# Keeping the attention output's planes on chip until the twelfth tile, and a gate with its weights stationary in four quarters

**Trace summary.** The page is one execution under the profiler, slowest core; times in us unless marked ns, Lnnn a source line. Parts: engine busy times, 40 slices in busy tenths (PEclk is TensorE's granted clock), DMA queues, the critical chain, the costliest instruction groups (busy, mean ns, idle before and its releaser), DMA issues.

```text
span 1180.4 us, 22142 instructions
## 1 busy us (share of the span) xinstructions
PE 1133.9 (96%) x6683; PEld 956.3 (81%) x6684; DVE 585.2 (50%) x685; ACT 378.8 (32%) x511; POOL 410.4 (35%) x397
## 2 busy tenths in 40 slices
PE   7998879999999999999999999699999999999998
PEld 7987858888888888888888888598888888888887
DVE  5777846557574665745647455443631323132120
ACT  3666124334353343443434334211111111111111
POOL 4442055526455363462745526422110202010000
PEclk9999799999999999999999999899999999999999
DMA  9886266957768586675786758632111201110001
GB/s 355 306 315 209 71 155 188 217 144 205 195 166 190 141 204 171 168 190 144 196 198 169 195 126 190 163 95 62 45 54 36 63 36 54 54 36 18 18 9 63
DMA packets 215956, 165.71 MB, mean 140 GB/s; under 512 B 178048, under 2 KB 179712, under 8 KB 215872
## 3 DMA queue, kind: packets, MB, share of 16 engines
q1 hardware_dynamic: 190192, 86.56, 27.8%
q0 software_dynamic: 18032, 62.66, 19.5%
q10 hardware_dynamic: 7680, 15.73, 3.5%
HBM read 95.19 MB, written 28.31 MB: 105 GB/s over the span
## 4 chain that ended last, share of the span: by engine, by line
PE 82%; DMA 2%; issue 1%; DVE 1%; POOL 1%; ACT 0%; ACTq 0%; POOLq 0%; SPq 0%; DVEq 0%
PE A_ps L1206 8%; PE A_ps L1208 8%; PE A_ps L1207 8%; PE H_ps L1206 8%; PE Y_ps L1206 8%; PE Y_ps L1208 8%; PE Y_ps L1207 8%; PE H_ps L1207 8%; PE H_ps L1208 8%; DMA hTp<-hp 2%; PE C_ps L1206 1%; PE X_ps L1206 1%; PE C_ps L1207 1%; PE X_ps L1207 1%; PE X_ps L1208 1%; PE C_ps L1208 1%
## 5 line engine op out<-in xcount | busy, mean ns | idle before, releaser
L473 POOL TENSOR_TENSOR wL<-raw,wH 128x1024 f32 (+1 forms) x68 | 175.0, 2574 | 132.4 <-ACT wH L676 122.2
L1206 PE MATMUL H_ps<-wH,xTH 128*128 (+1 forms) x424 | 168.3, 397 | 8.9 <-DVE xTL L966 5.3
L1206 PE MATMUL A_ps<-x2TH,wH 128*128 128x512 f32 (+1 forms) x456 | 174.8, 383 | 1.4 <-DVE x2TL L1037 1.4
L978 DVE COPY hc<-hTp 128x2048 uint16<-128x2048 uint16 x55 | 109.6, 1994 | 129.1 <-DMA hTp<-hp 129.1
L1208 PE MATMUL A_ps<-x2TH,wL 128*128 128x512 f32 (+1 forms) x456 | 172.6, 379 | 0.0
L1207 PE MATMUL A_ps<-x2TL,wH 128*128 128x512 f32 (+1 forms) x456 | 172.6, 378 | 0.0
L1206 PE MATMUL Y_ps<-wH,hTH 128*128 x424 | 166.2, 392 | 1.9 <-DVE hTL L983 1.9
L1208 PE MATMUL H_ps<-wH,xTL 128*128 (+1 forms) x424 | 166.7, 393 | 0.0
L1207 PE MATMUL H_ps<-wL,xTH 128*128 (+1 forms) x424 | 166.7, 393 | 0.0
L1207 PE MATMUL Y_ps<-wL,hTH 128*128 x424 | 166.0, 391 | 0.0
L1208 PE MATMUL Y_ps<-wH,hTL 128*128 x424 | 166.0, 391 | 0.0
(11 more groups left out here) (189 smaller groups left out, 1628.9 us busy)
## 6 DMA issues: line engine op xcount, KB each, us to landing
raw<-weights POOLq DMA_DIRECT2D x68, 512.0 KB, 4.6
y_rows<-ys ACTq DMA_DIRECT2D x53, 256.0 KB, 2.3
vS<-vW SPq DMA_DIRECT2D x24, 520.0 KB, 5.8
qs<-qT SPq DMA_DIRECT2D x24, 256.0 KB, 4.7
x_rows<-xp SPq DMA_DIRECT2D x24, 256.0 KB, 3.6
out<-raw SPq DMA_DIRECT2D x24, 256.0 KB, 2.0
kB<-kW SPq DMA_DIRECT2D x6, 892.0 KB, 8.9
raw<-weights SPq DMA_DIRECT2D x8, 512.0 KB, 3.7
```

What stands on the lines that cost most here:

```text
L473: pool.tensor_tensor(wL[:, bass.ds(at, CH)], raw[j][:], wH[:, bass.ds(at, CH)].bitcast(F32), ALU.subtract).then_inc(w_split, 1)
L978: dve.tensor_copy(hc[:].bitcast(U16).rearrange("p k (c two) -> p two k c", two=2), hTp[:].rearrange("p (two k) c -> p two k c", two=2)).th ...
L1206: mm(out_, xH, wH_, start=first, stop=False)
```

**Old kernel.**

| what | before |
| --- | --- |
| median of three runs | 1179.12 us |
| the profiled execution, its span | 1181.95 us, 1180.4 us |
| attention stage, first score to last gate | 6.2 to 114.1 us |
| TensorE busy (page) | 1133.9 us, 96% |
| TensorE busy from 30 to 60, and 60 to 90 us | 28.09 and 27.84 us |
| DMA share and rate from 0 to 30, 30 to 60, 60 to 90 us | 0.95, 354 GB/s; 0.86, 309 GB/s; 0.87, 306 GB/s |
| GpSimd's wait for queries (qD, line 443) from 30 to 100 us | 34.9 us, 17 times, longest 6.0 us |
| kB, qs, vS loads; x_rows stores | 892, 256, 520 KB; 256 KB each |

**Reference program.**

```python
# attention: q, k, v are (4, 8, 768, 64); chunks of 32 queries see 8 memory keys and up to 56 others
for c in range(nc):
    ...
    scores = scale * np.matmul(q_c, k_full.transpose(0, 1, 3, 2))
    a = softmax(scores)                      # last axis
    out[:, :, c_start:c_end] = np.matmul(a, v_full)
x = out.transpose(0, 2, 1, 3).reshape(3072, 512)
# experts
logits = x @ w_gate
noise_scale = np.log1p(np.exp(x @ w_noise))
noisy_logits = logits + noise_scale * noise
top2 = np.argpartition(-noisy_logits, 2, axis=1)[:, :2]
# each token: weighted sum of relu(x @ w1[e]) @ w2[e] over its two experts
# dense layer
h = np.maximum(np.maximum(x @ w1, x @ w2), x @ w3)
return h @ w_out
```

**Modification.** All 24 tiles' planes get a place of their own in SBUF, in the area in which the expert weights' high and low parts land later (`x_front` for 16 tiles, `x_last` for 8). The store of tile 0 is issued in step 12 of SyncE's loop, and one more in each step after it; those of tiles 12 to 19 come behind the loop and ahead of the first two loads of expert weights, the last four behind those. ScalarE's planes no longer wait for a store; its loop is written out. The engines that first write expert weights over the planes wait for the stores of the tiles concerned.

The keys of the next batch are loaded in four pieces, in steps 1 to 4 of a batch, in place of two halves in steps 1 and 2.

The gate of tiles 0 to 21 multiplies the other way round. Before, the transposed output (128 by 128) was stationary and 16 columns of gate weights were moved past it, for each of four blocks of the model dimension, summed in PSUM. Now a block's weights, padded with zeros to 32 columns, are stationary, the 128 tokens are moved, and the four blocks' partial logits land in four groups of 32 partitions. ScalarE copies these 128 by 128 values to SBUF, and a product with a 0/1 matrix of 16 columns sums the four quarters and turns them back, one step later. The last two tiles keep the old form.

```diff
+XG = U // 3
+XD = U // 2
...
-            def load_k(b, half):
+            def load_k(b, hp):
                 if b >= 2:
                     sp.wait_ge(scores, NT * (b - 1))
-                at = slice(half * HP // 2, (half + 1) * HP // 2)
-                sp.dma_start(kB[b % 2][:, at], kW[b, :, at]).then_inc(ld_k[b % 2], 16)
+                sp.dma_start(kB[b % 2][:, hp], kW[b, :, hp]).then_inc(ld_k[b % 2], 16)
...
-                if u % NT in (1, 2) and u // NT + 1 < B:
+                if 1 <= u % NT <= HP and u // NT + 1 < B:
                     load_k(u // NT + 1, u % NT - 1)
-                if 1 <= u < U - 2:
-                    store_x(u - 1, (u - 1) % 2)
+                if u >= XD:
+                    store_x(u - XD)
...
+            for u in range(U - XD, U - 4):
+                store_x(u)
             load_first(0)
             load_first(1)
-            for u in range(U - 3, U):
-                store_x(u, u % 2)
+            for u in range(U - 4, U):
+                store_x(u)
...
+            def lgT_copy(u, j, first=False):
+                act.wait_ge(gated4, u + 1)
+                if not first:
                     act.wait_ge(gated, u - 1)
-                act.copy(xTa[j][:], XT_ps[:]).then_inc(xta, 1)
+                act.copy(lgT[j][:], LG4).then_inc(lgT_ready, 1)
...
-            with act.Fori(0, U // 2 - 2) as i:
-                for j in range(2):
-                    u = 2 * i + 3 + j
-                    low(u, (1 + j) % 2)
-                    xta_copy(u - 1, j)
-                    planes(u - 1, i + 1, j)
-                    exps(u + 1, j)
-            low(U - 1, 1)
+            for u in range(3, U):
+                low(u, u % 2)
+                if u < U - 1:
+                    xta_copy(u - 1, (u - 1) % 2)
+                    lgT_copy(u - 2, u % 2, u == 3)
+                    planes(u - 1, (u - 1) % 2)
+                    exps(u + 1, (u + 1) % 2)
             high_first(0)
             high_first(1)
...
+            def gate_by_k(u, j, first=False):
+                pe.wait_ge(xta, u + 1)
+                if not first:
+                    pe.wait_ge(lgT_ready, u)
+                c = P // DK
+                for k in range(DK):
+                    last = mm(R_ps[k * c:(k + 1) * c, 0:P], wg[:, k, :], xTa[j][:, k, :], start=True, stop=True)
+                last.then_inc(gated4, 1)
+
+            def gate_sum(u, j):
+                pe.wait_ge(lgT_ready, u + 1)
+                mm(G_ps[:, u * 2 * NE:(u + 1) * 2 * NE], lgT[j][:], wg_sum[:], start=True, stop=True).then_inc(gated, 1)
...
                 probs_t(u, u % 2)
+                if u > 2:
+                    gate_sum(u - 3, (u - 3) % 2)
                 xa_t(u - 1, (u - 1) % 2)
-                gate(u - 2, u % 2)
+                gate_by_k(u - 2, u % 2, u == 2)
                 pvs(u)
+            gate_sum(U - 3, 1)
             gate(U - 2, 0)
```

More of the change, by code:

```diff
@@ L77, in build @@
         ident = sb("ident", [P, P])
-        wg = sb("wg", [P, DK, 2 * NE])
         upto = sb("upto", [P, P], BF16)
@@ L83, in build, with xp @@
         tokidx = sb("tokidx", [P, T], I32)
-        sb("to_row_9", [P, 8])
+        sb("to_row_9", [P, 72])
         sc = ExitStack()
-        sb("under_high_slot_0", [P, W], F32, sc)
+        sb("under_first_half", [P, W // 2], F32, sc)
+        x_last = sb("x_last", [P, U - 2 * XG, 2, D], U16, sc)
         kB = [sb(f"kB{i}", [P, HP, KL], F32, sc) for i in range(2)]
-        sb("under_low_slot_0", [P, 2 * W - 2 * HP * KL], F32, sc)
+        sb("to_low_ring", [P, W - 2 * HP * KL], F32, sc)
+        x_front = sb("x_front", [P, 2 * XG, 2, D], U16, sc)
         vS = [sb(f"vS{i}", [P, HP, 2, 2, VC], F32, sc) for i in range(NB)]
         qs = [sb(f"qs{i}", [P, HP, CPT, CHUNK], F32, sc) for i in range(NB)]
-        xp = [sb(f"xp{i}", [P, 2, D], U16, sc) for i in range(2)]
         sc.close()
+        def xp(u):
+            return x_front[:, u] if u < 2 * XG else x_last[:, u - 2 * XG]
         sc = ExitStack()
@@ L135, in build @@
         rden = sb("rden", [P, H], F32, sc)
-        sb("one_hots", [P, 4480], F32, sc)
+        wg = sb("wg", [P, DK, P // DK], F32, sc)
+        wg_sum = sb("wg_sum", [P, 2 * NE], F32, sc)
+        lgT = [sb(f"lgT{i}", [P, P], F32, sc) for i in range(2)]
+        sb("one_hots", [P, 3600], F32, sc)
         iota_rm = sb("iota_rm", [P, SPREADS * RS, TOPK * U], F16, sc)
@@ L227, in build @@
         H_bits = H_ps[:].bitcast(U16).rearrange("p (c two) -> p two c", two=2)
+        LG4 = R_ps[:, 0:P]
         LOG = G_ps[:, 0:U * 2 * NE].rearrange("p (u c) -> p c u", c=2 * NE)
@@ L250, in build @@
         normed = sem("normed")
-        x_stored = [sem(f"x_stored{i}") for i in range(2)]
+        x_stored = [sem(f"x_stored{i}") for i in range(3)]
         xta_ps = sem("xta_ps")
@@ L254, in build @@
         gated = sem("gated")
+        wg_zeroed = sem("wg_zeroed")
+        wg_summed = sem("wg_summed")
+        gated4 = sem("gated4")
+        lgT_ready = sem("lgT_ready")
         dch = sem("dch")
@@ L332, in load_k_first, with store_x @@
                 sp.dma_start(kB[0][:, :, at], kW[0, :, :, at]).then_inc(ld_k_first[piece], 16)
-            def load_k(b, half):
+            def load_k(b, hp):
                 if b >= 2:
                     sp.wait_ge(scores, NT * (b - 1))
-                at = slice(half * HP // 2, (half + 1) * HP // 2)
-                sp.dma_start(kB[b % 2][:, at], kW[b, :, at]).then_inc(ld_k[b % 2], 16)
-            def store_x(u, j):
+                sp.dma_start(kB[b % 2][:, hp], kW[b, :, hp]).then_inc(ld_k[b % 2], 16)
+            def store_x(u):
                 sp.wait_ge(x_planes, u + 1)
-                sp.dma_start(x_dram[bass.ds(u * P, P), :], xp[j][:].rearrange("p two c -> p (two c)")).then_inc(x_stored[j], 16)
+                sp.dma_start(x_dram[u * P:(u + 1) * P, :], xp(u).rearrange("p two c -> p (two c)")
+                             ).then_inc(x_stored[u // XG], 16)
             load_q(0)
@@ L349, in _ @@
             load_v(1)
-            sp.dma_start(wg[:], wgn).then_inc(ld_const, 16)
+            sp.wait_ge(wg_zeroed, 1)
+            sp.dma_start(wg[:, :, 0:2 * NE], wgn).then_inc(ld_const, 16)
             load_q(2)
@@ L417, in _ @@
                 sp.wait_ge(o_stored[j], 16 * (U // 2))
-                sp.wait_ge(x_stored[j], 16 * (U // 2))
                 sp.wait_ge(y_stored[j], 16 * ((T + 1 - j) // 2))
@@ L480, in _ @@
             pool.wait_ge(r_done, 1)
-            for j in range(2):
-                pool.wait_ge(x_stored[j], 16 * (U // 2))
+            for g in range(3):
+                pool.wait_ge(x_stored[g], 16 * XG)
             def gather_first(t):
@@ L571, in xta_copy @@
                 if not first:
+                    act.wait_ge(gated4, u - 1)
+                act.copy(xTa[j][:], XT_ps[:]).then_inc(xta, 1)
+            def lgT_copy(u, j, first=False):
+                act.wait_ge(gated4, u + 1)
+                if not first:
                     act.wait_ge(gated, u - 1)
-                act.copy(xTa[j][:], XT_ps[:]).then_inc(xta, 1)
+                act.copy(lgT[j][:], LG4).then_inc(lgT_ready, 1)
             def high_first(n):
@@ L582, in _, with planes @@
             act.preload_act_table_set("natural_log_exp_and_others")
-            def planes(u, r, j, first=False):
+            def planes(u, j):
                 act.wait_ge(normed, u + 1)
-                if not first:
-                    act.wait_ge(x_stored[j], 16 * r)
-                act.copy(xp[j][:],
+                act.copy(xp(u),
                          xa[j][:].bitcast(U16).rearrange("p (c two) -> p two c", two=2)).then_inc(x_planes, 1)
@@ L595, in _ @@
             xta_copy(0, 0, True)
-            planes(0, 0, 0, True)
+            planes(0, 0)
             exps(2, 0)
@@ L599, in _ @@
             xta_copy(1, 1, True)
-            planes(1, 0, 1, True)
+            lgT_copy(0, 0, True)
+            planes(1, 1)
             exps(3, 1)
-            with act.Fori(0, U // 2 - 2) as i:
-                for j in range(2):
-                    u = 2 * i + 3 + j
-                    low(u, (1 + j) % 2)
-                    xta_copy(u - 1, j)
-                    planes(u - 1, i + 1, j)
-                    exps(u + 1, j)
-            low(U - 1, 1)
+            for u in range(3, U):
[5 more added lines that the diff above has]
+                    exps(u + 1, (u + 1) % 2)
             high_first(0)
@@ L612, in _ @@
             xta_copy(U - 2, 0)
-            planes(U - 2, U // 2 - 1, 0)
+            lgT_copy(U - 3, 1)
+            planes(U - 2, 0)
             xta_copy(U - 1, 1)
-            planes(U - 1, U // 2 - 1, 1)
+            planes(U - 1, 1)
             act.wait_ge(r_abs, 1)
@@ L625, in _ @@
             act.activation(m_s[:, 5], m_s[:, 4], ACT.Exp).then_inc(r_a2, 1)
+            act.wait_ge(x_stored[2], 16 * XG)
             high_first(4)
@@ L697, in _ @@
                 y_out(j, 0, j, True)
-            for j in range(2):
```

(17 more changed lines are left out.)

**Effect.** Slower: a run takes 1.0% more time than it did.

The changed kernel takes 1190.9 us (median of four runs, 1187.4 to 1197.41) against 1179.54 us before (1178.63 to 1180.84): 1.0102 times as long, with a 95% interval of 1.0057 to 1.0147. The profiled execution took 1187.4 us, with a span of 1185.8 us (before 1181.95 and 1180.4), and was the quickest of the four. The spans of the others were 1188.9, 1189.8 and 1195.8 us, at mean granted TensorE clocks of 0.974, 0.974 and 0.971 against 0.978.

What follows compares the result with a forecast made beforehand. The prediction took TensorE's work to set the attention stage's pace, 3.89 us a step. Gains of 4.4 us (gate) and 5 us (key loads) less 1.5 us (late weights) made about 8 us: 1171 us, between 1166 and 1177 us.

Steps and rivals of the forecast that it cites:

- Four smaller loads, and no stores in the first half, should give back about 5 us of it: Attention stage, key loads: of some 6.4 us lost in long steps at tiles 5, 10 to 12, 17 and 18, about 5 us return.
- The part on late queries: Attention stage, long steps near the key loads: queries came late while DMA ran at its ceiling; relief within the 5 us gain.
- the sum: Whole kernel: 4.4 us from the gate plus 5 us at key loads less 1.5 us for late weights, about 8 us.
- 0.3 to 0.4 us less TensorE work a step: Gate, 22 steps: quarters 0.35 us and summing product 0.24 us replace 0.97 us; about 0.25 us to be had, 0.2 us counted.
- The rival by which the quarters don't overlap: Gate: eight 128-column records cost 0.12 us each, adding 0.25 us a step, weights later still: 1182 us; slower had chance 0.05.
- My 4.4 us: Attention stage, new gate: 0.2 us less in each of 22 steps, 4.4 us in all.
- the two gains: Attention stage: 4.4 us from the shorter gate and about 5 us from smaller key loads with no stores in the first half.
- 1.5 us for weights behind twelve stores: End of attention stage: first expert weights behind 3.1 MB of stores, taken by ScalarE before the last two outputs, delay about 1.5 us.

**Why the prediction was wrong.**

I forecast 1171 us, between 1166 and 1177, faster by some 8 us; the change made the kernel 11 us slower.

**The main cause: the fourth key load goes out too late.** In the new schedule a batch's keys are loaded in steps 1 to 4, and their first use follows one step after the fourth. For tile 18 it was issued at 76.13 us, TensorE wanted it at 79.35 us, it took 7.7 us from issue to landing, and the scores began at 83.83 us. TensorE's three waits for keys, 1.72, 2.35 and 4.48 us, are 8.5 us together. With the same four loads issued two by two in steps 1 and 2, nothing else altered, the kernel took 1179.79 us instead of 1190.9 us, 1.0002 times the kernel before (0.9986 to 1.0017), and no wait for keys was left. The four loads in four steps alone, put into the kernel before, made it 1.66% slower (1201.25 us). Putting the keys back into two halves in steps 1 and 2 takes away about as much with the first expert weights behind the stores (from 1.0102 to 1.0003 times the kernel before) as with them ahead of the stores (from 1.0084 to 0.9964).

**The step that failed: "Four smaller loads, and no stores in the first half, should give back about 5 us of it."** The step that failed counts only what the smaller loads take off the queue, 5 us of gain; it never sets the time of their issue beside that of their first use, although both could be read: the order of SyncE's loop, the pace of 3.89 us, and a landing of 8.9 us for a half in the page. In its place the runs showed 8.5 us of waits for keys. The part on late queries came out in the profiled execution, and not steadily: the long steps into tiles 11 and 17 went from 5.61 and 5.71 us to 3.65 and 3.64 us, 4.0 us together. In a trace with only the first expert weights issued earlier, which leaves the loop as it is, the step into tile 17 took 5.41 us again. With the keys in halves and the stores late, the step into tile 11 was 3.63 us, so that this relief doesn't need the smaller loads.

**The clock, which the sum left out.** After a wait for keys of 4.48 us the scores took 2.03 us in place of 1.15 us, with a granted clock of 0.50, that is 1.2 of 2.4 GHz, from 84 to 86 us. The Trainium skill, "TensorE: Matmul & The Clock Gate", Part 1, says that the gate lets 4 of 8 pulses pass in its low setting, tied to how busy the array has been; the trace agrees on the level, with 0.50 granted from 115 to 120 us. With the four key loads alone in the kernel before, one step after a wait of 4.69 us took 7.17 us in place of 3.89 us, at 0.50 throughout.

**The gate: right in size, its bound not shown.** I estimated 0.3 to 0.4 us less TensorE work a step, of which the copy that the value product waits for would let 0.25 us through, and counted 0.2 us; undisturbed steps fell from 3.89 to 3.64 us. The quarters cost 0.43 us (I had 0.35) and the sum 0.31 us (0.24), so that the work fell by 0.23 us from 0.97 us. That is nearly all of the 0.25 us by which the step fell, so that the copy need not have bounded anything; that the forecast of the step came out is partly luck. The rival by which the quarters don't overlap and a record of 128 columns costs 0.12 us is out: it costs 0.05 us. Whether because the quarters work side by side or because a block's weights have only 32 columns, no run separates. The Trainium skill, "TensorEngine Tiling (Array Packing)", When to Use Tiling, names this exchange: for a moving side of 32 columns (here 16, padded), swap the sides and tile the columns by four. The trace agrees on the direction, 0.05 us a record against 0.12.

**But the gate's gain could not reach the end by itself: not foreseen.** With the new gate and the planes on chip, but stores, keys and weights in the old order, the kernel took 1180.43 us, 0.9993 times the kernel before (0.9975 to 1.0011). My 4.4 us would be 0.9963, outside that interval. Quiet steps were 3.6 us, and the steps near the key loads stayed long or grew (18 to 19 from 3.91 to 5.69 us, for the most part at 1.2 GHz after two waits), so that the last tile's scores began at 102.29 us against 102.45. I had added the two gains as if they were independent; at tile 18 the scores began 0.1 us after queries for which GpSimd had waited 3.06 us, so the shorter step drew on the same transfers. With late stores, early keys and early weights the kernel took 0.9964 times as long (0.994 to 0.9987); the two intervals still overlap a little.

**The weights behind the stores: right in kind, too small.** I gave 1.5 us for weights behind twelve stores; only eight of them stand ahead of the weights. ScalarE came to its next output 1.8 us later, close to that; but TensorE waited 2.8 us for it, and its last gate took 1.89 us in place of 1.07 us, at 0.50 granted from 115 to 120 us; the end of the stage grew by 4.4 us. With the weights ahead of the stores 3.2 of these came back; 1.3 us stayed, with the new gate's copy and sum in the end of the stage, for which the forecast has no term. With the keys in halves in steps 1 and 2 the kernel took 1182.76 us; with the weights also ahead of the stores it took 1177.01 us, 0.9964 times the kernel before. I had counted the delay, and not the lower clock behind it.

**What stays open.** The profiled execution was 5.4 us of span longer than before, the medians differ by 11.4 us. The other executions had lower mean clocks (0.971 to 0.974 against 0.978), which fits more time at 1.2 GHz, but they have no trace. A pause of 1.34 us inside the value products ahead of the last tile's scores has no event in the profile that ended it. And no run has the late stores with the old gate, or four early key loads with early weights.

**What to carry to other kernels.**

Before a load is split and spread over steps, write down for its last piece the time of issue, the time of first use and the landing time under load; if the distance is shorter than the landing, the pieces have to start earlier, whatever the bytes per step say. A faster engine in a stage fed by a nearly full DMA can be worth nothing, as here, until the transfers are thinned out too. And anything put ahead of a load in an in-order queue is paid by whoever waits for that load, with the clock on top if it is TensorE.

**What the runs showed that I had not expected.**

A wait of 4 to 5 us costs TensorE more than its own length: the scores behind it took 2.03 us against 1.15 us, and with the four key loads alone 13.6 us of waits in three places, with the lower clock behind them, put the routing back by 18.9 us. It need not: after 1.72 us of waiting the scores took 1.20 us. While TensorE waited for keys the DMA moved 411 GB/s, and from 85 to 90 us, behind it, only 56 GB/s, as SyncE stood 8.4 us before a load whose buffer TensorE hadn't freed: the wait on one side made an idle stretch on the other.
